# Attention, a dense and a routed expert layer in one kernel: operand sums, routing and the first weight loads moved

## The diff under test

The sums of the next third's x operands move from steps 14 and 15 of a third to steps 10 to 13, into memory of their own instead of that of the ahead splitting, and `AHEAD_AT` is dealt out anew. Routing of a block is spread over three steps instead of two. Norm, its product with tau and the reciprocals become GpSimd operations (`pow` with 0.5 and with -1), the sum of the exponentials is accumulated by the exponential's own instruction (one for each tile), and ScalarE no longer alternates its square root and exponential tables. The last third is routed in a block of two tiles three times, the first of them while the last steps' additions still run. At the start, the gain product of x moves from ScalarE to VectorE, the first w1 is loaded after the tenth attention unit instead of the twelfth, and its sums, high and low parts and the next w1's high parts come earlier. The two register loads ahead of the first row tiles move before the wait for the scatter.

```diff
-    BTT = 3
-    NB = TT // BTT
+    BLOCKS = ((0, 3), (3, 6), (6, 9), (9, 12), (12, 14), (14, 16), (16, 18))
+    NB = len(BLOCKS)
+    BTT = max(b - a for a, b in BLOCKS)
...
-    AHEAD_AT = list(range(1, 14)) + [17, 19, 21] + list(range(22, 30)) + list(range(38, 46))
+    AHEAD_AT = list(range(1, 15)) + [17] + list(range(22, 31)) + list(range(39, 47))
+    XSUM_AT = (10, 11, 12, 13)
...
-    xsum_later = at("x_sums", [P, 3, 2, HT], F32, o)
+    xsum_later = at("x_sums", [P, 3, 2, HT], F32, o + 24576)
...
-                if u == 3 * KVS - 1:
+                if u == 9:
                     load_w1(0)
-                    load_w2(0)
+            load_w2(0)
...
-                    t = k // NU
-                    if t:
-
-                        sp.wait_ge(xo_lo_pool, OPS + 2 * t)
-                        sp.wait_ge(xo_lo_dve, 5 * t)
...
+            first_rows = [sp.value_load(tab_r[0:1, s:s + 1], min_val=0, max_val=E2 * CAP + P) for s in range(2)]
             sp.wait_ge(scattered, 16 * TT)
             for s in range(2):
-                r = sp.value_load(tab_r[0:1, s:s + 1], min_val=0, max_val=E2 * CAP + P)
-                sp.dma_start(xs[:, s, :], rows[bass.ds(r, P), :]).then_inc(first_rows_in, 16)
+                sp.dma_start(xs[:, s, :], rows[bass.ds(first_rows[s], P), :]).then_inc(first_rows_in, 16)
...
+            def norms(b):
+
+                first, end = BLOCKS[b]
+                ts, sz = slice(first, end), end - first
+                pool.wait_ge(sq_done, end)
+                g.tensor_tensor(norm[:, ts], ssq[:, ts], powers[:, 0:1].to_broadcast([P, sz]), ALU.pow).then_inc(norm_done, 1)
+                if b == 0:
+                    pool.wait_ge(tau_loaded, 16)
+                pool.wait_ge(norm_done, 2 * b + 1)
+                g.tensor_scalar(norm[:, ts], norm[:, ts], 1e-6, tauc[:, 0:1], ALU.add, ALU.mult).then_inc(norm_done, 1)
+                pool.wait_ge(norm_done, 2 * b + 2)
+                g.tensor_tensor(scl[:, ts], norm[:, ts], powers[:, 1:2].to_broadcast([P, sz]), ALU.pow).then_inc(scaled, 1)
+
+            def gates(b):
+
+                first, end = BLOCKS[b]
+                ts, sz = slice(first, end), end - first
+                pool.wait_ge(exp_done, end)
+                g.tensor_scalar(den[:, ts], den[:, ts], 1e-9, None, ALU.add).then_inc(den_done, 1)
+                pool.wait_ge(den_done, b + 1)
+                g.tensor_tensor(acc[:, ts, D], den[:, ts], powers[:, 1:2].to_broadcast([P, sz]), ALU.pow).then_inc(gate_done, 1)
...
             for m in range(4):
                 x_sums(0, m)
+            w1_sums(0)
             for i in X_ORDER[2:4]:
                 x_low(0, i)
-            w1_sums(0)
+            w1_lows(0)
             for i in X_ORDER[4:]:
                 x_low(0, i)
-            w1_lows(0)
             w1_sums(1)
             row_ids(0)
-            pool.wait_ge(x_out, UNITS)
             for k in range(STEPS):
                 t = k // NU
                 if k % NU == 0 and t:
...
...
-                if t + 1 < THIRDS and k % NU >= NU - 2:
-                    if k % NU == NU - 2:
-
-                        for s in range(2):
-                            pool.wait_ge(s_out[s], 32 * sum(x < k for x in AHEAD_AT))
-                    for m in range(2):
-                        x_sums(t + 1, 2 * (k % NU - NU + 2) + m)
+                if t + 1 < THIRDS and k % NU in XSUM_AT:
+                    if t == 0 and k % NU == XSUM_AT[0]:
+
+                        pool.wait_ge(x_out, UNITS)
+                    x_sums(t + 1, XSUM_AT.index(k % NU))
                 for b, at_ in ROUTE_AT.items():
+                    if k == at_:
+                        norms(b)
                     if k == at_ + 2:
+                        gates(b)
                         scatter(b)
-            for b in (NB - 2, NB - 1):
-                scatter(b)
+            norms(NB - 3)
+            norms(NB - 2)
+            gates(NB - 3)
+            scatter(NB - 3)
+            norms(NB - 1)
+            gates(NB - 2)
+            scatter(NB - 2)
+            gates(NB - 1)
+            scatter(NB - 1)
...
-                for i, at_ in zip(X_ORDER, (6, 8, 10, 12, 12, 13, 13)):
+                for i, at_ in zip(X_ORDER, (6, 8, 11, 11, 12, 13, 13)):
                     if u == at_:
                         x_high(0, i)
-                if u == UNITS - 2:
+                if u == 12:
                     w1_highs(0)
-            write_x(UNITS - 2)
             root(UNITS - 1)
+            A(unread[:, :], eps6[:, :], ACT.Exp)
+            w1_highs(1)
...
-                A(R["ex"][:, :, :], R["shift"][:, :, :], ACT.Exp).then_inc(exp_done, 1)
-
-                A(unread[:, b:b + 1], eps6[:, :], ACT.Sqrt)
+                for t in range(*BLOCKS[b]):
+                    j = t - BLOCKS[b][0]
+                    if t:
+                        act.wait_ge(exp_done, t)
+                    A(R["ex"][:, j, :], R["shift"][:, j, :], ACT.Exp, accum_out=den[:, t:t + 1]).then_inc(exp_done, 1)
...
-                if k + 1 < STEPS:
+                if k and k + 1 < STEPS:
                     w1_highs(k + 1)
+                w2_highs(k)
                 relu_first(k)
-                if k == 0:
-                    write_x(UNITS - 1)
                 relu_rest(k)
-                w2_highs(k)
                 if k in AHEAD_AT:
...
-                if t == TT - BTT + 1:
-                    exponentials(NB - 2)
+                if t == TT - 4:
+                    exponentials(NB - 3)
+            exponentials(NB - 2)
...
+            def write_x(u):
+
+                dve.wait_ge(xT_done, u + 1)
+                V.tensor_scalar(x_of(u), xT_bank, gcol[:, 0:1], None, ALU.mult).then_inc(x_out, 1)
...
+                if u >= 2:
+                    write_x(u - 2)
                 sums(u)
             scale(UNITS - 1, 1)
+            write_x(UNITS - 2)
...
+            def read_logits(b):
+
+                dve.wait_ge(lg_done, BLOCKS[b][1])
+                dve.wait_ge(scaled, b + 1)
+                step(V.tensor_tensor(r_("logit", b), in_bank(2, b), wide(scl[:, slice(*BLOCKS[b])], b), ALU.mult))
+                dve.sem_inc(lg_read, 1)
 
             def choose(b):
 
-                ts = slice(b * BTT, (b + 1) * BTT)
-                dve.wait_ge(lg_done, BTT * (b + 1))
-                step(V.tensor_scalar(over, ps[:, 2, HT:HT + BC].rearrange("p (t e) -> p t e", e=E2), tauc[:, 1:2], None, ALU.mult))
-                dve.sem_inc(lg_read, 1)
-                dve.wait_ge(ss_done, 4 * (b + 1))
-                step(V.tensor_scalar(col(0), norm[:, ts], 1e-6, None, ALU.add))
-                step(V.reciprocal(col(1), col(0)))
-                step(V.tensor_tensor(logit, over, wide(col(1)), ALU.mult))
-                step(V.tensor_reduce(col(2), logit, AX.X, ALU.max))
-                V.tensor_tensor(shift, logit, wide(col(2)), ALU.subtract).then_inc(shifted, 1)
-                step(V.tensor_tensor(eq, logit, wide(col(2)), ALU.is_equal))
-                step(V.tensor_tensor(over, eq, per_e(iota_e[:, :]), ALU.mult))
-                step(V.tensor_reduce(col(3), over, AX.X, ALU.min))
-                V.tensor_tensor(oh, per_e(iota_e[:, :]), wide(col(3)), ALU.is_equal).then_inc(oh_ready, 1)
-
-            def gate(b):
-
-                ts = slice(b * BTT, (b + 1) * BTT)
-                dve.wait_ge(exp_done, b + 1)
-                step(V.tensor_reduce(col(4), ex, AX.X, ALU.add))
-                step(V.tensor_scalar(col(4), col(4), 1e-9, None, ALU.add))
-                step(V.reciprocal(acc[:, ts, D], col(4)))
+                step(V.tensor_reduce(col(2, b), r_("logit", b), AX.X, ALU.max))
+                step(V.tensor_tensor(r_("eq", b), r_("logit", b), wide(col(2, b), b), ALU.is_equal))
+                step(V.tensor_tensor(r_("index", b), r_("eq", b), per_e(iota_e[:, :], b), ALU.mult))
+                step(V.tensor_reduce(col(3, b), r_("index", b), AX.X, ALU.min))
+                V.tensor_tensor(r_("oh", b), per_e(iota_e[:, :], b), wide(col(3, b), b), ALU.is_equal).then_inc(oh_ready, 1)
+                if b:
+                    dve.wait_ge(exp_done, BLOCKS[b][0])
+                V.tensor_tensor(r_("shift", b), r_("logit", b), wide(col(2, b), b), ALU.subtract).then_inc(shifted, 1)
+
+            def read_ranks(b):
+
+                n = (BLOCKS[b][1] - BLOCKS[b][0]) * E2
+                dve.wait_ge(rank_done, b + 1)
+                step(V.tensor_tensor(r_("rank", b), in_bank(3, b), per_e(run[:, :], b), ALU.add))
+                V.tensor_tensor(run[:, :], run[:, :], ps[:, 3, HT + n:HT + n + E2], ALU.add).then_inc(rank_read, 1)
 
             def place(b):
 
-                dve.wait_ge(rank_done, b + 1)
-                step(V.tensor_tensor(rank, ps[:, 3, HT:HT + BC].rearrange("p (t e) -> p t e", e=E2), per_e(run[:, :]), ALU.add))
-                V.tensor_tensor(run[:, :], run[:, :], ps[:, 3, HT + BC:HT + BC + E2], ALU.add).then_inc(rank_read, 1)
```

(127 more changed lines are left out.)

19 lines of the change are left out of this document (2 added, 17 removed).

## What the kernel has to compute

```python
# attention, per batch and head (4 x 8 heads, 576 rows, 64 wide)
kv = einsum('bhsd,bhse->bhde', k, v)
out = einsum('bhsd,bhde->bhse', q, kv)
out = out / sqrt(mean(out * out, -1) + 1e-6) * g_norm
x = out.transpose(0, 2, 1, 3).reshape(2304, 512)
# dense layer: 4 experts, w1 512 x 1024, w2 1024 x 512
p = domain_probs / (domain_probs.sum(-1, keepdims=True) + 1e-9)
x1 = sum(p[:, e:e+1] * (maximum(x @ w1[e], 0) @ w2[e]) for e in range(4))
# routed layer: each row goes to one of 8 experts
xn = x1 / (norm(x1, axis=-1) + 1e-6)
en = emb / (norm(emb, axis=-1) + 1e-6)
logits = xn @ en.T / tau
idx = argmax(logits, 1)
ex = exp(logits - logits.max(-1)); gate = (ex / (ex.sum(-1) + 1e-9))[range(N), idx]
out[row] = gate[row] * (maximum(x1[row] @ w1b[idx[row]], 0) @ w2b[idx[row]])
```

## Where the time went without the edit

| what | us |
|---|---|
| median of 3 runs | 1208.43 |
| the profiled execution | 1207.54 |
| its span | 1206.0 |
| TensorE matmuls busy | 1142.7 (95%) |
| VectorE busy | 683.2 (57%) |
| ScalarE busy | 481.5 (40%) |
| GpSimd busy | 621.7 (52%) |

### Its profile

The page is one execution under the profiler, slowest core; times in us unless marked ns, Lnnn a source line. Parts: engine busy times, 40 slices in busy tenths (PEclk is TensorE's granted clock), DMA queues, the critical chain, the costliest instruction groups (busy, mean ns, idle before and its releaser), DMA issues.

```text
span 1206.0 us, 18496 instructions
## 1 busy us (share of the span) xinstructions
PE 1142.7 (95%) x6184; PEld 1007.1 (84%) x6185; DVE 683.2 (57%) x1125; ACT 481.5 (40%) x818; POOL 621.7 (52%) x490
## 2 busy tenths in 40 slices
PE   8978999999989999999979999999988999999996
PEld 8877999999877888999978888999877888888884
DVE  3457777777566768777565658777542221212211
ACT  5874444444245544444334434444241222222211
POOL 0468777777856667777756558777310111111100
PEclk9989999999989999999989999999989999999999
DMA  9945777777215357777302136777457868418960
GB/s 230 256 121 198 285 268 263 269 262 276 98 42 202 123 191 262 280 270 268 123 24 86 53 114 233 282 267 269 158 223 278 321 230 323 187 52 321 360 240 13
DMA packets 113939, 250.84 MB, mean 208 GB/s; under 512 B 28997, under 2 KB 59717, under 8 KB 105680
## 3 DMA queue, kind: packets, MB, share of 16 engines
q1 hardware_dynamic: 108896, 235.22, 56.1%
q0 software_dynamic: 4800, 14.72, 3.3%
q10 hardware_dynamic: 176, 0.02, 0.0%
HBM read 170.99 MB, written 79.98 MB: 208 GB/s over the span
## 4 chain that ended last, share of the span: by engine, by line
PE 45%; POOL 33%; issue 12%; DVE 4%; DMA 3%; ACT 2%; SPq 1%; POOLq 0%; DVEq 0%; ACTq 0%
PE ps L1154 13%; PE ps L1156 13%; PE ps L1155 13%; POOL w_lo L465 7%; POOL w_lo L472 6%; POOL w_sums L453 4%; POOL w_sums L450 4%; POOL w_lo L461 3%; POOL w_sums L455 2%; POOL w_sums L451 2%; POOL w_lo L462 2%; DMA w_raw<-in_moe_w_dram 2%; PE ps L1336 2%; DVE x_rows L888 1%; DVE x_ops_lo L901 1%
## 5 line engine op out<-in xcount | busy, mean ns | idle before, releaser
L1154 PE MATMUL ps<-w_hi,hT_hi 128*128 128x512 f32 x576 | 229.3, 398 | 16.6 <-DVE x_rows L888 11.9
L1154 PE MATMUL ps<-x_ops_hi,w_hi 128*128 128x384 f32 x672 | 228.3, 340 | 15.9 <-DVE sum L858 9.9
L888 DVE SCALAR_TENSOR_TENSOR x_rows<-ps,dense_probs,x_rows 128x512 f32<-128x512 f32 x270 | 195.3, 744 | 69.0 <-PE ps L1156 68.7
L1156 PE MATMUL ps<-w_hi,hT_lo 128*128 128x512 f32 x576 | 227.2, 394 | 0.0
L1155 PE MATMUL ps<-w_lo,hT_hi 128*128 128x512 f32 x576 | 227.1, 394 | 0.0
L1156 PE MATMUL ps<-x_ops_hi,w_lo 128*128 128x384 f32 x672 | 226.9, 338 | 0.0
L1155 PE MATMUL ps<-x_ops_lo,w_hi 128*128 128x384 f32 x672 | 226.5, 337 | 0.0
L472 POOL TENSOR_TENSOR w_lo<-w_raw,w_hi 128x1024 fp32r<-128x1024 f32 x48 | 115.7, 2410 | 139.2 <-ACT w_hi L654 139.2
L571 POOL DMA_INDIRECT out_dram<-y_rows,row_ids x22 | 22.5, 1021 | 239.6 <-PE ps L1302 198.8
L1154 PEld LDWEIGHTS ps<-x_ops_hi,w_hi 128*128 128x128 f32 x672 | 127.0, 189 | 22.6 <-DVE sum L858 13.5
L1154 PEld LDWEIGHTS ps<-w_hi,hT_hi 128*128 128x128 f32 x576 | 109.6, 190 | 39.6 <-issue 15.0
(11 more groups left out here) (193 smaller groups left out, 1983.6 us busy)
## 6 DMA issues: line engine op xcount, KB each, us to landing
w_slots<-split_parts SPq DMA_DIRECT2D x64, 1024.0 KB, 6.2
w_raw<-in_moe_w_dram SPq DMA_DIRECT2D x96, 512.0 KB, 3.5
ahead_raw<-in_moe_w_dram SPq DMA_DIRECT2D x64, 512.0 KB
split_parts<-ahead_hi SPq DMA_DIRECT2D x64, 512.0 KB
split_parts<-ahead_lo SPq DMA_DIRECT2D x64, 512.0 KB
row_tile<-dispatched_rows POOLq DMA_DIRECT2D x20, 257.0 KB, 6.1
kvq<-in_k_dram SPq DMA_DIRECT2D x16, 288.0 KB, 5.8
kvq<-in_v_dram SPq DMA_DIRECT2D x16, 288.0 KB, 6.6
```

The costliest lines, as they stand in the source:

```text
L888: V.scalar_tensor_tensor(acc[:, t, 0:D], ps[:, 4 + n % 4, :], pr[:, t, e:e + 1], acc[:, t, 0:D], ALU.mult, ALU.add).then_inc(y_used, 1)
L1154: mm(out_, ah, bh, start=(first and m == 0), stop=False, skip_group_check=not final or not first)
L1156: last = mm(out_, al, bh, start=False, stop=(final and m == n - 1), skip_group_check=not final or not first)
```

## Timing with the edit

Run time went down by 2.8%.

| | us |
|---|---|
| kernel before, median of 4 (1207.44 to 1210.19) | 1207.96 |
| changed kernel, median of 4 (1174.11 to 1175.93) | 1174.74 |
| ratio, 95% interval | 0.9723 (0.9706 to 0.974) |
| span of the profiled execution, before and after | 1206.0, 1173.4 |

A forecast was written before the change was run, and what follows sets the result against it. TensorE was taken to bound the kernel in steady steps, with gains where it waits for others. Savings of 15, 6, 3 and 5 us, 29 in all, took 1208.4 us to 1179 us, range 1170 to 1190.

The forecast's parts named there:

- 15 us at the two ends of a third: Ends of a third: x sums made in steps 10 to 13 remove 11.9 us of waits and 1.7 us low clock each.
- 6 at the start: Start of the dense layer: step 1's 4.4 us wait goes, 1 to 2 us at step 0, part of low clock.
- 3 in the routed steps: Routed steps: half of TensorE's 9.9 us of waits for VectorE's sum saved, less what GpSimd's powers and waits give back.
- 5 in the tail: Tail: 2.2 us load gap goes, one routing round overlaps the additions, only two scatters follow the last slots; 5 us.
- spread chains save half: Routed steps: spreading the routing chains halves ten waits for VectorE's sum, 9.9 us; after GpSimd's costs, 3 us.
- The fear that GpSimd's queue would make `w_lo` late: Routed steps: GpSimd waits in its queue, 4.4 us at eight steps is 35 us, time 1214 us; chance of slower 0.04.
- With both first w1 split sooner it goes: Start, step 1: TensorE's longest wait for w_lo, 4.4 us, vanishes once both first w1 are split earlier; part of 6 us.

## Afterwards

### Why the prediction held, and which steps of it were wrong

The forecast was 1179 us (1170 to 1190), summed from 15 us at the two ends of a third, 6 at the start, 3 in the routed steps and 5 in the tail. Measured: 1174.74 us against 1207.96 before, with a split of the span's 32.6 us, by TensorE's work, into 16.0, 5.0, 4.0 and 7.6. The total came inside the range, but two of the four terms rest on causes that the runs don't bear out, so that their sizes came near by luck, and the second largest cause was not in the sum.

**The main cause: x sums made early.** In the kernel before, GpSimd finished the sums for the next third near the end of its step 15; VectorE, which works in order, waited 8.85 us for the first operand made from them with its additions behind that, and TensorE, whose down product needs the PSUM banks (its output memory) that the additions empty, stood 5.97 us and then ran slow. The prediction said that making them in steps 10 to 13 takes all this away, at both ends of a third. With the sums put back alone the changed kernel took 1191.11 us; with the sums moved alone the kernel before took 1194.32 us against 1210.06 beside it. In both pairs the steps around the two ends differ by 16.0 us, half of the gain, against 15 forecast: in the pair with the kernel before, 11.9 us of waits and 4.1 us in slow matmuls, for which the forecast had 3.4.

**Missed: the order of w2's high part.** The diff moves ScalarE's high part of w2 ahead of the relus, and the prediction doesn't price it. With that put back alone the changed kernel took 1186.79 us, 12 us more: by TensorE's work 7.6 us in the routed steps, 3.8 in the tail and 0.8 at the ends of a third. What it would give the kernel before by itself was not run. The row that pointed to it was on the page before: GpSimd's low part of w2 idled 139.2 us for this high part, up to 13.1 us at a time. I passed over it since GpSimd is not the bottleneck.

**Wrong step: routed steps.** The step "spread chains save half" of the 9.9 us of waits for VectorE's sum came near in size (4.0 us against 3) and had the cause wrong. TensorE's waits for the sum in the routed steps did fall, from 8.6 us to 1.5, and to 2.7 with w2's high part late. But in that kernel other waits for VectorE took their place (3.4 us behind its reading of the logits, 4.2 behind its additions), and the routed steps took 3.5 us more than in the kernel before in the second third and the same in the last. So the spread chains, with their powers on GpSimd, gave nothing without the new order of w2. That it pays by leaving GpSimd time for its powers, gates and scatters is argued, and what the new `AHEAD_AT` does here was not separated. The fear that GpSimd's queue would make `w_lo` late came to nothing in the changed kernel: no wait of TensorE for it is left.

**Wrong step: the start.** "With both first w1 split sooner it goes", I wrote of the wait of 4.4 us for step 1's `w_lo`. It went, but with w1 loaded and split late again the kernel kept the ratio of 0.9723 and reached step 15 at 310.7 us against 310.6 (like starts spread by 2.2 us). What had delayed that part was GpSimd's wait for x of the last attention unit, which the diff moves to step 10: with it put back alone the wait for `w_lo` is back at 4.7 us, and step 3 comes 2.0 to 4.2 us later than in three kernels that have the changed kernel's start. The traces say why: the first steps hang on the load of step 2's w1, which in the kernel before was issued 5.1 us after the last gain product, behind GpSimd's split of step 1's w1, and in the changed kernel at once. That is all of the 4.9 us up to step 3; the gain product on VectorE ended 0.4 us sooner, and a slower transfer took 0.5 back. What holds the start now is SyncE's own wait for x ahead of that load, which the change leaves in place. No run puts the gain product back on ScalarE.

**Mis-sized: the tail, 5 forecast, 7.6 measured.** The gap between the last scatter's landing and the load of the first row tile fell from 2.2 to 0.7 us, as forecast. The terms that were mis-sized are the blocks of two, and w2's high part, which had no price. With the last third routed by threes the changed kernel's tail takes 10.1 us more; with w2's high part late it takes 3.8 us more. Against them stand the powers on GpSimd, 0.72 us for a root of 128x2 and 0.69 us for a reciprocal, where VectorE's reciprocal of 128x3 took 0.18 us. By threes, with the other savings in place, the tail is 2.5 us longer than before (1.4 us against the kernel before with the sums moved, which has the same tail); that the powers are the reason is argued, as no run puts them back on VectorE.

### What to carry to other kernels

Where an engine works in order, look at its longest idle times even if it is not the bottleneck: a wait in the middle of its queue (GpSimd's 139.2 us for w2) delays what stands behind it. Moving that wait gave 12 us, and without it the other work added to GpSimd in the routed steps gave nothing. Inputs of a rare event, such as the change of operands at the end of a third, are best made some steps ahead; that alone gave 16 us of 1208. And several moves in one diff should each be priced: here the label of a change (w1 sooner) and the line that brought the gain (a wait moved) were not the same. When a wait goes, look for its twin on another engine: here SyncE's, on the same x.

### What was not expected of the hardware

VectorE's subtraction of two SBUF tensors stretches while GpSimd runs one. In a routed step of the changed kernel (timeline, start, us, instruction):

```profile
453.19 0.56 DVE L895 SCALAR_TENSOR_TENSOR hT_lo<-ps,hT_hi 128x384 fp32r<-128x384 f32 x1 [0.47 <-ACT hT_hi L715]
...
453.80 2.40 POOL L468 TENSOR_TENSOR w_lo<-w_sums,w_hi 128x1024 fp32r<-128x1024 f32 x1
...
454.12 4.85 DVE L902 SCALAR_TENSOR_TENSOR hT_lo<-sum,hT_hi 128x384 fp32r<-128x384 f32 x1
...
456.17 2.38 POOL L475 TENSOR_TENSOR w_lo<-w_raw,w_hi 128x1024 fp32r<-128x1024 f32 x1
```

The instruction at 453.19, with one input in PSUM, takes its 0.56 us beside GpSimd. The one at 454.12, of the same size but with both inputs in SBUF, starts 0.32 us after a GpSimd instruction and takes 4.85 us: it ends at 458.97, 0.4 us behind the second of two GpSimd instructions that ran back to back. The next VectorE work starts at 458.89. The order of w2 makes a stretch of this kind a habit: the third low part of h took 0.55 us in the median with the old order and 2.20 us with the new. That costs 56.7 us over 48 steps, but VectorE's busy time grows by 8.4 us only (722.2 us with the old order in the changed kernel, 730.6 with the new), mainly because its 64 subtractions for the ahead splitting, which have two SBUF inputs too, fall from 111.8 to 81.1 us. It costs nothing in quiet steps (15.53 us with either order). The Trainium skill, SBUF — State Buffer, section "SBUF: two separate sides", says that VectorE with two SBUF inputs and a GpSimd instruction that reads SBUF share a port pair under an exclusive lock, and that the one that starts first has it for its whole instruction while the other is fully blocked. The trace agrees that the later one is held, with 4.85 us for one of 0.55; but it was held through a second GpSimd instruction, too, that started 2.05 us after it, and in the kernel with the old order of w2 one that started 0.17 us ahead of GpSimd's took 5.33 us.

The granted clock in a stretch differs between kernels that do the same work there. The stretch up to the mark of step 18 took 19.2 us in the changed kernel and 20.6, 20.8, 21.0 and 22.3 us in four kernels with edits elsewhere. At the two ends of that list TensorE's longest wait there was of like size, 2.4 and 2.7 us, but the granted clock of the 25 us around it 1.00 and 0.86. The difference, 3.1 us, is as large as the forecast's term for the routed steps.
